# Block attention and gated experts on one core: a new order of the attention turns, and more of the first expert step inside the last turn

## The edit

The turns are ordered anew on the four engines. On TensorE the scores of chunks 0 and 1 stand side by side at the head of a turn, the transposes of chunk 2 at its end instead of the head of the next, and the inverse row sums of a pair are spread (`spread_inverse`) one turn later than before, so that the scaling, the high and the low part of x also come one turn later. The inverse row sums are computed at the end of the pair's own turn. Moving and adding the outputs is cut into single heads. The q/k loads of pair p+1 are issued before the v load of pair p, and the second w1 load before the first w2 load. The last turn now holds both parts of the first up product (`first_up` with g), the split of the second w1 tile and the sums of the first w2 tile; the second `hidden` of step 0 follows right behind the turns. The waits that the new order needs are added. The amount of arithmetic is the same.

```diff
@@ -377,8 +377,10 @@
             load_v(0)
             load_v(1)
             sp.dma_start(gate_raw[:, :, :], gates).then_inc(gate_spread, 16)
+            load_qk(2)
             for p in range(2, PAIRS):
-                load_qk(p)
+                if p + 1 < PAIRS:
+                    load_qk(p + 1)
                 load_v(p)
                 if p == 3:
                     sp.wait_ge(gate_step, GATE_STEPS)
@@ -387,8 +389,8 @@
                     sp.wait_ge(gates_kept, 16)
                     load_gates(0)
             load_w1(0)
+            load_w1(1)
             load_w2(0)
-            load_w1(1)
             for s in range(STEPS):
                 b, i = s // STAGES, s % STAGES
                 if s > 0:
@@ -452,6 +454,7 @@
                                         ALU.mult, ALU.mult).then_inc(tail_scaled, 1)
 
             def widen_inverse(p):
+                pool.wait_ge(inv_ready, p + 1)
                 wait(pool, inv_spread, p)
                 nc.gpsimd.tensor_copy(inv_wide[:, :, :, :],
                                       inv_sum[:, 0:FULL, :].unsqueeze(3).to_broadcast([P, FULL, 2, D])).then_inc(inv_wide_ready, 1)
@@ -468,15 +471,16 @@
 
             for t in range(PAIRS + 1):
                 if t > 0:
+                    widen_inverse(t - 1)
                     scale_tail(t - 1)
-                    widen_inverse(t - 1)
-                if t < PAIRS - 1:
+                if t > 2:
+                    x_lo_of(t - 3)
+                if t + 1 < PAIRS:
                     split_qk(t + 1)
                 if t < PAIRS:
                     split_v(t)
-                if t > 1:
-                    x_lo_of(t - 2)
-            x_lo_of(PAIRS - 1)
+            for p in (PAIRS - 2, PAIRS - 1):
+                x_lo_of(p)
             for r in range(2):
                 clear_zeros(r)
 
@@ -484,6 +488,9 @@
         def _(act):
             def exp(p, c, parts=None):
                 act.wait_ge(max_ready, CHUNKS * p + c + 1)
+                if c == 0:
+
+                    wait(act, eps_added, p)
                 for h in parts or parts_of(c):
 
                     for n in (h,) if c < FULL else (0, 1):
@@ -499,12 +506,11 @@
                 src, dst = t_probs(n, c, pT_hi)
                 nc.scalar.copy(dst, src).then_inc(t_hi[n], 1)
 
-            def move_output(n, p):
-                act.wait_ge(x_done[n], p + 1)
-                for h in heads_of_part[n]:
-                    at, size, words = place_of(n, h)
-                    nc.scalar.copy(x_moved[h * D:(h + 1) * D, at:at + size],
-                                   banks[(1 - h) * D:(2 - h) * D, X_BANK[n], words:words + size]).then_inc(x_moved_out[n], 1)
+            def move_output(n, p, h):
+                act.wait_ge(x_done[n], len(heads_of_part[n]) * (p + 1))
+                at, size, words = place_of(n, h)
+                nc.scalar.copy(x_moved[h * D:(h + 1) * D, at:at + size],
+                               banks[(1 - h) * D:(2 - h) * D, X_BANK[n], words:words + size]).then_inc(x_moved_out[n], 1)
 
             def x_hi_of(p):
                 act.wait_ge(x_scaled, p + 1)
@@ -566,57 +572,67 @@
             nc.scalar.copy(qk_hi[0][:, QW:QK], qk_raw[0][:, QW:QK]).then_inc(qk_first, 1)
 
             for t in range(PAIRS + 1):
-                before, now = t > 0, t < PAIRS
+                now, before = t < PAIRS, t > 0
+                if now:
+                    exp(t, 0)
+                else:
+                    w1_hi_of(1)
                 if before:
                     transposed_hi(t - 1, 3, 0)
-                    move_output(0, t - 1)
-                if now:
-                    exp(t, 0)
+                if now:
+                    exp(t, 1, (0,))
                 if before:
                     transposed_hi(t - 1, 3, 1)
-                if now:
-                    exp(t, 1, (0,))
+                if t > 2:
+                    x_hi_of(t - 3)
+                if now:
+                    exp(t, 1, (1,))
                 if before:
                     transposed_hi(t - 1, 4, 0)
-                if now:
-                    exp(t, 1, (1,))
-                if before:
                     transposed_hi(t - 1, 4, 1)
-                if t > 1:
-                    x_hi_of(t - 2)
+                    move_output(0, t - 1, 0)
+                if now:
+                    exp(t, 2)
+                if before:
+                    move_output(0, t - 1, 1)
+                if now:
+                    transposed_hi(t, 0, 0)
+                    transposed_hi(t, 0, 1)
+                    exp(t, 3)
+                    transposed_hi(t, 1, 0)
+                    transposed_hi(t, 1, 1)
+                else:
+                    w2_hi_of(0)
+                if before:
+                    move_output(1, t - 1, 0)
+                if now:
+                    exp(t, 4)
+                    transposed_hi(t, 2, 0)
+                else:
+                    h_hi_of(0, 0)
+                if before:
+                    move_output(2, t - 1, 1)
+                if now:
+                    transposed_hi(t, 2, 1)
                 if t == PAIRS - 1:
                     w1_hi_of(0)
-                if now:
-                    exp(t, 2)
-                    transposed_hi(t, 0, 1)
-                    transposed_hi(t, 0, 0)
-                    exp(t, 3, (0,))
-                    transposed_hi(t, 1, 0)
-                    transposed_hi(t, 1, 1)
-                if before:
-                    move_output(1, t - 1)
-                if now:
-                    exp(t, 3, (1,))
-                if before:
-                    move_output(2, t - 1)
-                if now:
-                    transposed_hi(t, 2, 0)
-                    transposed_hi(t, 2, 1)
-                    exp(t, 4)
+            x_hi_of(PAIRS - 2)
+            sums_hi_of(0)
+            h_hi_of(0, 1)
             x_hi_of(PAIRS - 1)
 
-            w1_hi_of(1)
             for s in range(STEPS):
                 b, begins = s // STAGES, s > 0 and s % STAGES == 0
                 if s > 0 and s + 1 < STEPS:
                     w1_hi_of(s + 1)
-                h_hi_of(s, 0)
-                if begins and b > 1:
-                    keep_p1(b - 1)
-                w2_hi_of(s)
-                if s < STAGES:
-                    sums_hi_of(s)
-                h_hi_of(s, 1)
+                if s > 0:
+                    h_hi_of(s, 0)
+                    if begins and b > 1:
+                        keep_p1(b - 1)
+                    w2_hi_of(s)
+                    if s < STAGES:
+                        sums_hi_of(s)
+                    h_hi_of(s, 1)
                 if not plain(s):
                     h_hi_of(s, 2)
                 if begins and b == 1:
@@ -641,6 +657,9 @@
 
             def inverse(p):
                 dve.wait_ge(eps_added, p + 1)
+
+                wait(dve, inv_wide_ready, p)
+                wait(dve, tail_scaled, p)
                 nc.vector.reciprocal(inv_sum[:, :, :], sum_eps[:, :, :]).then_inc(inv_ready, 1)
 
             def transposed_lo(p, c, n):
@@ -649,15 +668,15 @@
                 nc.vector.tensor_tensor(dst, src, t_probs(n, c, pT_hi)[1].bitcast(F32),
                                         ALU.subtract).then_inc(t_drained[n], 1)
 
-            def add_output(n, p):
+            def add_output(n, p, h):
                 if n == 0:
+
                     wait(dve, x_ready, p - 1)
                 dve.wait_ge(x_moved_out[n], len(heads_of_part[n]) * (p + 1))
-                for h in heads_of_part[n]:
-                    own = slice(h * D, (h + 1) * D)
-                    at, size, words = place_of(n, h)
-                    nc.vector.tensor_tensor(x_sum[own, p % 2, at:at + size], banks[own, X_BANK[n], words:words + size],
-                                            x_moved[own, at:at + size], ALU.add).then_inc(x_added[n], 1)
+                own = slice(h * D, (h + 1) * D)
+                at, size, words = place_of(n, h)
+                nc.vector.tensor_tensor(x_sum[own, p % 2, at:at + size], banks[own, X_BANK[n], words:words + size],
+                                        x_moved[own, at:at + size], ALU.add).then_inc(x_added[n], 1)
 
             def scale_output(p):
 
@@ -806,49 +825,61 @@
             dve.wait_ge(zeroed, 2)
 
             for t in range(PAIRS + 1):
-                before, now = t > 0, t < PAIRS
-                if before:
-                    add_eps(t - 1)
+                now, before, earlier = t < PAIRS, t > 0, t > 1
                 if now:
                     row_max(t, 0)
                 if before:
-                    inverse(t - 1)
+                    transposed_lo(t - 1, 2, 1)
+                if now:
+                    row_max(t, 1)
+                else:
+                    w1_lo_of(1)
+                if earlier:
+                    add_output(2, t - 2, 1)
+                if before:
                     transposed_lo(t - 1, 3, 0)
-                if now:
```

(183 more changed lines are left out.)

## What the kernel has to compute

```python
# q, k, v: (4, 8, 576, 64); domain_probs: (2304, 4); w1: (4, 512, 1024); w2: (4, 1024, 512)
scores = matmul(q, k.transpose(0, 1, 3, 2)) / sqrt(64)
scores = where(i // 64 >= j // 64, scores, -1e9)
scores = scores - max(scores, axis=-1, keepdims=True)
attn = exp(scores)
attn = attn / (sum(attn, axis=-1, keepdims=True) + 1e-9)
x = matmul(attn, v).transpose(0, 2, 1, 3).reshape(2304, 512)
p = domain_probs / (domain_probs.sum(-1, keepdims=True) + 1e-9)
out = 0
for e in range(4):
    h = maximum(x @ w1[e], 0)
    out += p[:, e:e + 1] * (h @ w2[e])
```

## Where the time went without the edit

| | |
|---|---|
| time, median of 3 runs (lowest to highest) | 1026.12 us (1025.17 to 1029.83) |
| time of the profiled execution | 1024.21 us, span 1022.4 us, mean granted clock 0.993 |
| PE busy | 975.5 us (95%) |
| PE weight load busy | 851.2 us (83%) |
| DVE busy | 716.4 us (70%) |
| ACT busy | 492.4 us (48%) |
| POOL busy | 159.8 us (16%) |
| chain that ended last | PE 83%, DVE 6%, ACT 6%, DMA 2%, issue 2%, POOL 1% |

### Profiler output for the unedited kernel

One profiled execution on the slowest core, in us unless ns is written; L12 is line 12 of the kernel. 1 busy time (PEld: TensorE's weight loads), 2 busy tenths in 40 slices (PEclk: granted clock), 3 DMA queues, 4 the chain that ended last, 5 costly groups with the idle time before them and its releaser, 6 DMA issues.

```text
span 1022.4 us, 15731 instructions
## 1 busy us (share of the span) xinstructions
PE 975.5 (95%) x6060; PEld 851.2 (83%) x6060; DVE 716.4 (70%) x1188; ACT 492.4 (48%) x930; POOL 159.8 (16%) x199
## 2 busy tenths in 40 slices
PE   7889999987999999999999999999999999999997
PEld 6777777766888888899999989999989999998886
DVE  6878788876676776666666776766677667677664
ACT  5778888874443443434333433433433434343443
POOL 6477777730000000000000000000000000000000
PEclk9999999998999999999999999999999999999999
DMA  3332222223755655866566675666666756565653
GB/s 101 77 117 52 71 68 74 76 76 115 255 169 194 214 175 199 290 221 210 184 213 197 195 270 194 200 212 187 219 212 208 220 180 210 193 205 185 186 170 119
DMA packets 71002, 176.74 MB, mean 173 GB/s; under 512 B 27024, under 2 KB 27536, under 8 KB 70928
## 3 DMA queue, kind: packets, MB, share of 16 engines
q1 hardware_dynamic: 70928, 175.73, 53.7%
HBM read 154.18 MB, written 21.53 MB: 172 GB/s over the span
## 4 chain that ended last, share of the span: by engine, by line
PE 83%; DVE 6%; ACT 6%; DMA 2%; issue 2%; POOL 1%; SPq 0%; DVEq 0%; ACTq 0%; POOLq 0%
PE banks L970 37%; PE banks L1099 23%; PE banks L1064 12%; PE banks L950 3%; PE banks L929 3%; PE banks L910 2%; ACT probs L494 2%; ACT pT_hi L500 2%; DMA w_raw<-w 1%; PE banks L912 1%; DVE pT_lo L649 1%; ACT x_moved L506 1%; DVE neg_max L635 1%; PE banks L962 1%; DVE w_lo L685 1%
## 5 line engine op out<-in xcount | busy, mean ns | idle before, releaser
L542 ACT CAST h_hi<-h_sum 128x512 fp32r<-128x512 f32 (+2 forms) x208 | 132.4, 637 | 305.9 <-DVE h_sum L738 199.2
L970 PE MATMUL banks<-x_lo,w_hi 128*128 128x512 f32 (+1 forms) x640 | 238.5, 373 | 11.2 <-DVE h_sum L738 10.4
L970 PE MATMUL banks<-x_hi,w_lo 128*128 128x512 f32 (+1 forms) x640 | 237.2, 371 | 0.0
L970 PE MATMUL banks<-x_hi,w_hi 128*128 128x512 f32 (+1 forms) x640 | 235.9, 369 | 0.0
L738 DVE SCALAR_TENSOR_TENSOR h_sum<-banks,gate 128x512 f32<-128x512 f32 (+1 forms) x160 | 101.9, 637 | 172.3 <-PE banks L970 172.2
L1099 PE MATMUL banks<-w_hi,h_lo 128*128 128x256 f32 (+1 forms) x672 | 192.2, 286 | 0.3
L1099 PE MATMUL banks<-w_hi,h_hi 128*128 128x256 f32 x672 | 190.1, 283 | 0.0
L1099 PE MATMUL banks<-w_lo,h_hi 128*128 128x256 f32 x672 | 190.1, 283 | 0.0
L769 DVE TENSOR_TENSOR h_lo<-h_sum,h_hi 128x512 fp32r<-128x512 f32 (+2 forms) x208 | 139.3, 708 | 36.6 <-ACT h_hi L542 31.2
L970 PEld LDWEIGHTS banks<-x_lo,w_hi 128*128 128x128 f32 x640 | 121.3, 189 | 33.6 <-issue 8.7
L970 PEld LDWEIGHTS banks<-x_hi,w_hi 128*128 128x128 f32 x640 | 121.0, 189 | 20.9
(11 more groups left out here) (89 smaller groups left out, 1362.3 us busy)
## 6 DMA issues: line engine op xcount, KB each, us to landing
w_raw<-w SPq DMA_DIRECT2D x160, 512.0 KB, 3.7
w_hi<-sums_d SPq DMA_DIRECT2D x48, 512.0 KB, 5.7
w_lo<-sums_d SPq DMA_DIRECT2D x48, 512.0 KB, 6.6
qk_raw<-qk SPq DMA_DIRECT2D x15, 608.0 KB, 5.1
sums_d<-w_hi SPq DMA_DIRECT2D x16, 512.0 KB, 4.3
sums_d<-w_lo SPq DMA_DIRECT2D x16, 512.0 KB, 5.1
v_raw<-v SPq DMA_DIRECT2D x32, 160.0 KB, 2.7
gate<-gates_d SPq DMA_DIRECT2D x16, 256.0 KB, 6.3
```

Source lines behind the costliest of these rows:

```text
L542: nc.scalar.copy(h_hi[r][:, first:end, 0:half], h_sum[r][:, first:end, 0:half]).then_inc(h_hi_done, 1)
L970: last = nc.tensor.matmul(banks[:, UP_BANK, 0:size], a[r][:, g, c * P:(c + 1) * P], b[:, x], start=c == 0 and i == 0, stop=c == KC - 1 and ...
```

## Measured

New time over old: 0.9768, so faster.

The kernel after the change took 1002.98 us (median of 4, 1001.76 to 1003.31) against 1025.66 us (1025.17 to 1029.83) for the kernel before in the same comparison: ratio 0.9768, 95% interval 0.9741 to 0.9795, 22.7 us less. The way was the one forecast, and the size was not: 13 us were forecast, and 1003.0 lies under the range's lower end of 1004. One execution further down, of the kernel with TensorE's order back, was disturbed (3324 us, its 128x512 matmuls 1.01 us long instead of 0.37) and is left out.

The account below looks back on a forecast made before the run. The prediction took TensorE as nearest the bound, with turns of some 13 us a latency chain through TensorE, DVE and ACT. Gains of 7.5, 3 and 3 us, 13.5 in sum, took 1026.1 to 1012.6 us; range 1004 to 1021.

Parts of the forecast that it names:

- third term: Order inside fifteen turns: some of TensorE's 12.5 us of listed waits shorten, others are exposed; gain 3 us.
- The hand-over: Turns to experts: work moved into the last turn removes nearly all of TensorE's wait and slow clock; gain 7.5 us.
- The load: q/k load issued a turn earlier: removes GpSimd's 5.2 us wait and TensorE's loss of 0.7 + 1.9 us; gain 3 us.
- The way to be slower: In the turns, GpSimd starts only after the previous turn's inverse is spread: 1 us longer each, 1032 us; slower 0.07.

## Looking back

### Why the prediction was wrong in size and right in direction

**The main cause of the 22.7 us is the shorter steady turn: 13.15 us became 12.08 us, over thirteen like turns about 14 us of the 21.4 us by which the profiled spans differ. The prediction gave this step 3 us, and there it failed.**

**The step that was mis-sized.** The third term of the prediction was the order inside the turns. It added up the waits that the trace lists for TensorE from 30 to 210 us (4.8 + 4.3 + 3.4 = 12.5 us, of 13.7 turns and not of all fifteen, as it said) and took a quarter of them, 3 us, since other waits would be exposed. The measured gain is above the whole sum: 1.07 us in each of the 13.7 turns of that stretch, 14.6 us. Two things were wrong. The listed waits were not all the idle time: over eight steady turns TensorE was idle 1.22 us a turn before ((105.23 - 95.50) / 8) and 0.54 after. The prediction's own row of 15 us, with 13.69 us busy, held this: 1.15 us a turn, against 0.91 in the list. And the busy time was not fixed: for the same matmuls it fell from 11.94 to 11.53 us a turn. The matmuls of nearly every shape are recorded as long as before (the transposes 0.281 and 0.282 us each), so what fell is for the most part the room between their starts, inside the time that the profile calls busy. So of the 1.1 us that a turn lost, 0.7 are idle time and 0.4 lay inside the busy time. The Trainium skill, Perfetto Trace Analysis (Identifying the Most-Contended Engine), warns of this: the busy share of matmuls isn't a good measure of how near the engine is to its limit, and the busy share of the weight loads is one of the two that it names in its place. This case agrees: over the same eight turns the matmuls' busy time fell by 3.4% and the weight loads' by 1.9% (79.33 to 77.85 us). By the weight loads TensorE was 75% full before and 81% after, by the matmuls 91% and 95%.

**What the order did.** Before, a turn was a chain through TensorE, ScalarE and VectorE, each of which stood for another inside its own fixed order: from 100 to 165 us ScalarE waited 9.9 us for TensorE's transposes, and 2.1 us after. The chain of work of 120 to 152 us, shares by line, before and after:

```profile
by line: PE banks L950 16.0%; PE banks L929 13.4%; PE banks L910 13.0%; ACT probs L494 9.7%; ACT pT_hi L500 8.7%; PE banks L912 8.4%; DVE neg_max L635 7.1%; DVE pT_lo L649 6.2%; issue 4.7%; ACT x_moved L506 4.6%; DVE x_sum L659 3.9%; PE ban
```

```profile
by line: ACT probs L501 29.4%; issue 17.2%; ACT x_moved L512 10.9%; DVE pT_lo L668 9.6%; ACT pT_hi L507 7.2%; DVE neg_max L648 5.8%; PE banks L960 5.1%; DVE sum_eps L656 4.8%; DVE x_sum L686 4.3%; PE banks L981 3.2%; DVE x_sum L678 1.8%; PE
```

Before, the three largest shares are TensorE's: the products with v (L950), the transposes (L929), the scores (L910). After, the chain runs mostly on ScalarE (L501 the exponentials, L512 and L507 its copies) with VectorE between, and TensorE has 5.1% and 3.2%. Over eight turns ScalarE is now 91% busy and VectorE 93% (83% and 80% before), and TensorE 95%. All three are nearly full; which of them sets the 12.08 us, no run shows. The Trainium skill, TensorE: Matmul & The Clock Gate (the table at its head), says that the queues of ScalarE and VectorE are strictly first in, first out. The runs agree: one exponential put back behind two copies and a moved output made the turn 0.86 us longer.

**What VectorE's busy time holds.** VectorE's work is the same in both kernels, yet its busy time rose from 10.57 to 11.23 us a turn. The small addition to the row sums (`sum_eps`, ten numbers in each of 128 partitions) took 0.16 us before and 0.76 after. It now stands beside a long GpSimd instruction, and ends with it:

```profile
164.54 0.86 POOL L447 TENSOR_TENSOR v_split<-v_raw,v_split 128x320 fp32r<-128x320 f32 x1
```

```profile
164.67 0.77 DVE L656 TENSOR_SCALAR sum_eps<-prob_sum 128x10 f32<-128x10 f32 x1 [0.37 <-ACT probs L501]
```

In the four turns of the kernel after in which no GpSimd instruction overlaps it, it takes 0.17 us; in the other twelve 0.64 to 0.77 us. With one exponential back it starts later beside GpSimd's pair of these instructions, and takes 0.93 to 0.96 us in the steady turns, again to GpSimd's end. So about 0.6 us a turn of VectorE's busy time after is a wait for GpSimd. The chain after has this line with 4.8%. The two turns after pair 1 and pair 2, in which it takes 0.17 us, are 11.7 and 11.8 us long instead of 12.08, and with the q/k loads back a turn in which it takes 0.73 us is 12.04 us long and the next, in which it takes 0.18, 11.77. So the meeting seems to cost up to 0.3 us a turn; moving it was not tried.

**The parts don't add.** With ScalarE's exponentials alone earlier in the old order the kernel took 1028.1 us, with the spreading of the inverse row sums (four transposes on TensorE) alone one turn later 1029.4 us, with both 1029.1 us, against 1027.6 and 1027.4 us for the kernel before beside them. Their turns were 13.21, 13.13 and 13.17 us against 13.15: no gain. Out of the new order, each was worth much: with the spread back the turn was 12.64 us (1014.1 us), with one exponential back 12.94 us (1017.5 us), and with the first half of TensorE's order back 15.4 us (1056.0 us). The prediction said that some waits would shorten and others be exposed, and that is what a single move does. The change moved all engines together, and then of the 12.5 us of TensorE's listed waits 3.6 are left (beside a new one of 3.4 in the last turn). What else the gain needs beside ScalarE's exponentials and the late spread isn't separated: the two together gave nothing in the old order, and what the new one has beyond them is TensorE's order, VectorE's, and the places of ScalarE's copies. TensorE's old order in the new kernel made the engines wait for one another, which shows that the orders must fit, and not what TensorE's is worth. Alone in the old kernel it can't run: ScalarE's old order would stand in a circle with it (the exponential of chunk 0 behind the moved output, that output behind the scores of chunk 2, and these behind that exponential).

**The hand-over.** Forecast: 7.5 us, from a wait of 6.0 us of TensorE for the first hidden block and twelve matmuls at a granted clock of 0.61. With the expert work put back behind the turns the wait came back with 6.3 us, and the stretch from the last row maximum to the first down product became 7.0 us longer (31.44 against 24.43 us); the time was 1009.5 us, 5.4 to 6.5 us more. The mechanism was right. The whole change gives less here, 3.45 us in that stretch and 1.0 us in the turn before it, since the new order also put the split of the first weight tile late: TensorE waits 3.4 us for it in the last turn, at a granted clock of 0.58 just behind. That was not foreseen.

**The load.** Forecast: 3 us. With the q/k loads issued in the old order the kernel took 1008.0 us, 3.6 to 5.0 us more, with one turn of 16.4 us instead of 12.1. The mechanism was right, and the size nearly: 2.8 us in the trace before, 4.3 in this one.

**The way to be slower.** The prediction named GpSimd, which now waits for the spread of the pair before, and feared a turn 1 us longer. It does wait, 6.1 us from 100 to 165 us, and is 85% busy, and no engine is listed as waiting for it in these turns. It costs something in another way: the 0.6 us a turn inside VectorE's busy time.

**The range.** Its lower end of 1004 is 22.1 us under the kernel before. With 7.5 and 3 us for the hand-over and the load it left the order of the turns at most 11.6 us, and the order gave about 14.

### What to carry to other kernels

Where several in-order engines are each 80 to 90% busy in a loop, the listed waits of the fullest engine don't bound what a new order can give. Start from its whole idle time over whole turns (here 1.22 us a turn, where the list had 0.91 and the gain was 1.07), and know that its busy time can shrink as well; to compare two orders, take the time for a fixed number of matmuls. The next engine's busy time is no safe floor either: VectorE's 10.57 us a turn became 11.23. Don't judge a part of such an order only by trying it alone in the old one, where it may give nothing, but also by taking it out of the new. When work is moved in front of a hand-over, look at what now stands right before the first instruction that needs it.

### What the runs showed of the hardware

A small VectorE instruction that meets a long GpSimd one can last until that one ends: the addition to the row sums took 0.76 us so, and 0.16 to 0.17 us with no GpSimd instruction beside it. The profile counts this as VectorE's busy time and lists no wait.

TensorE's clock went with the order of the work: with the first half of TensorE's old order in the new kernel it was busy 99.74 of 123.20 us over eight turns and the granted clock was 0.94, where the kernel before, busy 95.50 of 105.23 us, had 1.00. So the waits were paid twice: the same matmuls took 12.5 us of busy time a turn instead of 11.5.

And a short row of small VectorE instructions is dear where others wait: the nine small instructions that make the gates take 2.9 us in the kernel after and hold up the next row maximum, and ScalarE stands 3.5 us for it at the head of the second turn (before, where they stood inside the second turn, 4.08 us; with the expert work back they took 4.6 us and ScalarE stood 5.25 us).

```profile
ACT probs L501 <- DVE neg_max L648: 3.5, 1, 3.5
```
